# Gated linear attention with two expert layers: the order of clamps, clears and loads around the first chunks

## What was changed

On the sync queue, the loads of v for chunks 0 and 1 are added (they were on ScalarE's queue), and the third f load comes ahead of the second q and k. VectorE clamps the first pair of f, then clears PSUM and the state, then makes the first trailing part, and only then clamps the second pair. The clearing of `row` goes to GpSimd, which no longer waits for the zeroed buffers. ScalarE puts the two logarithms of the second pair behind the factors of chunk 0. In chunk 0 of the loop the third trailing part comes right behind the masking of the scores. In the loop the clamps stand at odd chunks n, for pair (n + 7) / 2, where they stood at even n for pair (n + 6) / 2.

```diff
             load_f(1)
+            load(sp, "v", 0)
+            load_f(2)
             load(sp, "q", 1)
             load(sp, "k", 1)
-            load_f(2)
+            load(sp, "v", 1)
...
-            pool.wait_ge(zero_ok, 8)
+            pool.memset(row[96:P], 1.0).then_inc(set0, 1)
+            pool.wait_ge(set0, 4)
...
-            def softplus(m):
+            def raised(m):
                 f = flat(f_ring[m % RING])
                 act.wait_ge(clamped, m + 1)
                 act.activation(f, f, ACT.Exp, scale=-1.0).then_inc(e_done, 1)
+
+            def logs(m):
+                f = flat(f_ring[m % RING])
                 act.wait_ge(e_done, m + 1)
                 if m >= 2:
                     act.wait_ge(sum_done, m - 1)
                 act.activation(flat(p_hi[m % 2]), f, ACT.Ln, bias=1.0).then_inc(p_high, 1)
                 act.wait_ge(p_high, m + 1)
                 act.activation(f, f, ACT.Ln, bias=1.0).then_inc(p_done, 1)
+
+            def softplus(m):
+                raised(m)
+                logs(m)
...
-            load(act, "v", 0)
-            load(act, "v", 1)
             act.sem_inc(xt_kept, 1)
             softplus(0)
-            softplus(1)
+            raised(1)
             scales(0)
+            logs(1)
             scales(1)
...
-            dve.memset(a_sb[:], 0.0).then_inc(zero_ok, 1)
-            dve.memset(row[96:P], 1.0).then_inc(zero_ok, 1)
-            dve.memset(pair_bank[:], 0.0).then_inc(zero_ok, 1)
-            dve.memset(xy_bank[:], 0.0).then_inc(zero_ok, 1)
-            dve.memset(state[0][:], 0.0).then_inc(state_ready, 1)
-            dve.memset(state[1][:], 0.0).then_inc(zero_ok, 1)
-            dve.wait_ge(later_ok, 2)
-            dve.tensor_copy(later[:], ones_later[:]).then_inc(later_ok, 1)
             dve.wait_ge(ident_ok, 2)
...
-            dve.tensor_reduce(fold[:], ident[:].rearrange("p (j s) -> p s j", j=4), AX.X, ALU.add
-                              ).then_inc(select_ok, 1)
-            dve.wait_ge(zero_ok, 8)
-            dve.wait_ge(mask_ok, 2)
+            dve.wait_ge(later_ok, 2)
+            dve.tensor_copy(later[:], ones_later[:]).then_inc(later_ok, 1)
+            dve.memset(a_sb[:], 0.0).then_inc(zero_ok, 1)
...
             clamp(0)
+            dve.memset(pair_bank[:], 0.0).then_inc(zero_ok, 1)
+            dve.memset(xy_bank[:], 0.0).then_inc(zero_ok, 1)
+            dve.memset(state[0][:], 0.0).then_inc(state_ready, 1)
+            dve.memset(state[1][:], 0.0).then_inc(zero_ok, 1)
+            trailing_p(0)
             clamp(1)
-            trailing_p(0)
+            dve.tensor_reduce(fold[:], ident[:].rearrange("p (j s) -> p s j", j=4), AX.X, ALU.add
+                              ).then_inc(select_ok, 1)
+            dve.wait_ge(zero_ok, 7)
+            dve.wait_ge(mask_ok, 2)
+            scale(0)
             clamp(2)
             trailing_p(1)
-            scale(0)
             scale(1)
...
                 dve.copy_predicated(a_sb[:], mask, ps_a).then_inc(a_masked, 1)
+                if n == 0:
+                    trailing_p(2)
...
-                if n % 2 == 0 and n + 6 < N:
-                    clamp((n + 6) // 2)
-                if n == 0 or n % 2 == 1 and n + 5 < N:
+                if n == 0:
+                    clamp(3)
+                if n % 2 == 1 and n + 5 < N:
                     trailing_p((n + 5) // 2)
+                if n % 2 == 1 and n + 7 < N:
+                    clamp((n + 7) // 2)
```

More of the change, by code:

```diff
@@ L1094, in _ @@
             pe.wait_ge(later_ok, 3)
-            pe.wait_ge(zero_ok, 8)
+            pe.wait_ge(zero_ok, 7)
             pe.wait_ge(xt_zero, GR)
```

## What the kernel has to compute

```python
def _attn_ref(q, k, v, f_logit):            # B, H, S, D = 4, 8, 768, 48
    f = 1.0 / (1.0 + np.exp(-f_logit))
    for t in range(S):
        state = f[:, :, t, :, None] * state + np.einsum('bhd,bhe->bhde', k[:, :, t], v[:, :, t])
        y[:, :, t] = np.einsum('bhd,bhde->bhe', q[:, :, t], state)

x = attn_out.transpose(0, 2, 1, 3).reshape(B * S, H * D)     # 3072 x 384
x = _moe_ref(x, phi, w1, w2)      # soft routing to 32 slots, 8 experts 384 -> 1024 -> 384
return _moe2_ref(x, w_in, w_out)  # 384 -> 2048, exponential linear unit, -> 384
```

## Baseline

| what | value |
|---|---|
| median of 3 runs | 436.71 us (434.31 to 438.39) |
| profiled execution, its own time | 434.38 us |
| its span in the trace | 432.7 us |
| PE / DVE / ACT / POOL busy, share of the span | 90% / 68% / 50% / 12% |
| mean granted TensorE clock | 0.974 |
| PE busy in 0:10, 10:20, 20:30, 30:40 us | 0.00, 5.49, 5.91, 9.34 us |
| first chunk's state updates on PE start | 19.90 us |
| last chunk's x is copied | 149.49 us |

### Its profile

How to read it: one execution, slowest core, us unless ns; L and a number is a source line. 1 busy time by engine, 2 the same in 40 slices (tenths; PEclk the granted TensorE clock), 3 DMA queues, 4 the chain that set the end, 5 groups by cost and what they waited for, 6 DMA issues and landing times.

```text
span 432.7 us, 12677 instructions
## 1 busy us (share of the span) xinstructions
PE 391.2 (90%) x5243; PEld 341.4 (79%) x5243; DVE 294.1 (68%) x554; ACT 215.0 (50%) x388; POOL 51.3 (12%) x66
## 2 busy tenths in 40 slices
PE   0658898989999979995999999999999999999995
PEld 0546787877788833444899999999999999999995
DVE  7546677868765454218987877877777787777771
ACT  2845567777753211136554554544554554545441
POOL 3222222322222000026300000000000000000000
PEclk9969999999999969996999999999999999999999
DMA  9896899999997499990000200020020001002002
GB/s 185 183 226 145 212 243 239 275 257 254 229 255 210 145 425 421 405 366 8 2 0 2 73 2 0 0 73 0 0 73 0 0 28 45 0 1 74 0 2 73
DMA packets 101560, 55.46 MB, mean 128 GB/s; under 512 B 90400, under 2 KB 95520, under 8 KB 100640
## 3 DMA queue, kind: packets, MB, share of 16 engines
q1 hardware_dynamic: 76576, 50.44, 39.8%
q10 hardware_dynamic: 24960, 4.72, 5.7%
HBM read 50.38 MB, written 4.72 MB: 127 GB/s over the span
## 4 chain that ended last, share of the span: by engine, by line
PE 83%; DVE 7%; ACT 5%; issue 3%; DVEq 0%
PE xy_bank L1276 8%; PE bank L1276 7%; PE bank L1277 7%; PE bank L1278 7%; PE xy_bank L1278 7%; PE xy_bank L1277 7%; PE xy_bank L1019 5%; PE xy_bank L1010 3%; PE bank L979 3%; PE bank L971 3%; PE pair_bank L1000 3%; PE bank L1027 3%; PE bank L1254 2%; PE pair_bank L1254 2%; PE bank L984 2%
## 5 line engine op out<-in xcount | busy, mean ns | idle before, releaser
L921 DVE TENSOR_SCALAR g_e<-g_e 128x512 f32<-128x512 f32 x96 | 47.4, 494 | 44.6 <-ACT g_e L621 44.6
L1276 PE MATMUL bank<-w_hi,g_hi 128*128 128x384 f32 x192 | 65.1, 339 | 4.7 <-DVE g_lo L931 4.7
L931 DVE TENSOR_TENSOR g_lo<-g_sb,g_hi 128x512 fp32r<-128x512 f32 x96 | 65.5, 682 | 0.1
L1277 PE MATMUL bank<-w_lo,g_hi 128*128 128x384 f32 x192 | 65.3, 340 | 0.0
L1276 PE MATMUL xy_bank<-w_hi,g_hi 128*128 128x384 f32 x192 | 65.0, 339 | 0.0
L1278 PE MATMUL bank<-w_hi,g_lo 128*128 128x384 f32 x192 | 64.6, 336 | 0.0
L1278 PE MATMUL xy_bank<-w_hi,g_lo 128*128 128x384 f32 x192 | 64.5, 336 | 0.0
L1277 PE MATMUL xy_bank<-w_lo,g_hi 128*128 128x384 f32 x192 | 64.5, 336 | 0.0
L625 ACT ACTIVATE g_hi<-g_sb 128x512 fp32r<-128x512 f32 x96 | 60.0, 625 | 5.6 <-DVE g_sb L926 5.5
L621 ACT ACTIVATE g_e<-bank 128x512 f32<-128x512 f32 x48 | 28.6, 598 | 54.6 <-PE bank L1254 54.6
L621 ACT ACTIVATE g_e<-pair_bank 128x512 f32<-128x512 f32 x48 | 28.7, 597 | 47.8 <-PE pair_bank L1254 47.8
(11 more groups left out here) (169 smaller groups left out, 670.0 us busy)
## 6 DMA issues: line engine op xcount, KB each, us to landing
w_sb<-in_moe_w_dram SPq DMA_DIRECT2D x24, 512.0 KB, 5.3
w_sb<-in_moe_w_dram SPq DMA_DIRECT2D x16, 384.0 KB, 7.6
w_sb<-in_moe_w_dram SPq DMA_DIRECT2D x4, 1536.0 KB, 15.3
f_ring<-in_f_logit_dram SPq DMA_DIRECT2D x12, 384.0 KB, 5.2
v_ring<-in_v_dram ACTq DMA_DIRECT2D x24, 192.0 KB, 4.4
q_ring<-in_q_dram SPq DMA_DIRECT2D x24, 192.0 KB, 3.9
k_ring<-in_k_dram SPq DMA_DIRECT2D x24, 192.0 KB, 4.1
out_dram<-o_sb SPq DMA_DIRECT2D x6, 768.0 KB, 3.5
```

Of the source, the lines that this page charges most:

```text
L921: dve.tensor_scalar(g_e[r][:], g_e[r][:], -1.0, 0.0, ALU.add, ALU.min).then_inc(low_done, 1)
L931: dve.tensor_tensor(g_lo[r][:], g_sb[r][:], g_hi[r][:].bitcast(F32), ALU.subtract).then_inc(lo_done, 1)
L1276: pe.matmul(o, hi, w_hi[:, fc, :], start=fc == 0, stop=False)
L1277: pe.matmul(o, hi, w_lo[fc // (FC2 // 2)][:, fc % (FC2 // 2), :], start=False, stop=False)
```

## On the chip

Change in run time: -2.6%.

The kernel after takes 424.2 us (median), against 435.51 us for the kernel before in the same comparison: a ratio of 0.9738, 95% interval 0.9686 to 0.9791; the medians differ by 11.3 us. The two profiled executions took 423.9 and 434.38 us, with spans of 422.2 and 432.7 us.

The account below looks back on a forecast made before the run. Start bound by a latency chain across engines, the loop mostly by TensorE with pauses for that chain; 2.9 + 2.7 + 3.2 = 8.8 us off 436.71 gives 427.9, shaded to 428.5 us, range 424 to 433.

Parts of the forecast that it names:

- The start: Before chunk 0: clears and helper tiles, about 3.9 us, moved behind the first clamp start the chain about 2.9 us sooner.
- Chunk 0: Third trailing part right behind the masking starts near 22.6 us, not 25.34, cutting TensorE's 4.09 us idle; worth about 2.7 us.
- What the first chunks took back: Some saved time may turn into waits for q, k or decay rows; forecast shaded from 427.9 to 428.5 us.
- The loop's clamps: Later chunks: clamping a chunk sooner removes ScalarE's 1.14 us wait, three times in all; about 3.2 us.
- The later stages: After attention: their loads start when attention frees their space, so they were expected to move along; no size given.
- The way to the other side: v loads delay f, q, k; odd chunks' trailing part plus clamp delay VectorE's copy 0.5 us; about 441 us, slower 0.04.

## Review

### Why the prediction was right, and where its sizes were off

Forecast were 428.5 us (424 to 433) and faster; measured were 424.2 us against 435.51, at the lower end of the range. The direction and the three places were right, and the sum of 8.8 us was too small: the attention ended 10.9 us sooner in the trace. The main cause of the gain is that the chain clamp, exponential, logarithms, trailing part, sum, for which TensorE waits, was freed of work that had stood ahead of it on VectorE, and that in chunk 0 TensorE's clock, with its wait cut short, stayed at full rate. Put back alone, the start cost 4.9 us, the third trailing part 4.5 us and the loop's clamps 4.6 us (medians of 429.09, 428.71 and 428.84 us against 424.2), while the loads of v and f put back cost nothing that can be measured (424.37 us). By the ratios to the kernel before, run again beside each, the three lose 6.1 to 6.2 us each, so their sizes are known to one or two us only. They add up to more than 11.3 us either way. In the traces they move the last x copy by 2.88, 5.58 and 4.15 us, 12.6 together against 10.94 for the whole change. Part of the surplus is that what is put back also moves TensorE's short stalls in the first chunks, and with them the clock: with the third trailing part put back the clock fell a second time in chunk 2, with the clamps put back it fell in chunk 1, and in the kernel after it fell in neither.

**The start (forecast 2.9 us): 3.46 us.** The step held that data, landing near 5.6 us, would set the first clamp once the clears were behind it. It started at 5.03 us, behind VectorE's last helper without idle time, so the data was there sooner than the median landing time of 4.8 us after issue said. Of the 3.9 us of clears counted as moved behind the clamp, the clear of `row` (0.91 us) went to GpSimd instead. That v went out of the way played no part: with the v loads back on ScalarE's queue the first clamp came at 5.07 us, and with the old order on VectorE it came at 8.47 us whatever the loads.

**Chunk 0 (forecast 2.7 us): 4.96 us within the chunk.** This is the term that was mis-sized. The trailing part came at 18.87 us, right behind the masking, and the stretch from chunk 0's state updates to its sum fell from 6.77 to 3.76 us, 3.0 us, about as forecast; TensorE's wait for the part in it fell from 4.09 to 1.28 us. What the forecast left out is that the wait of 4.09 us also lowered TensorE's clock for what follows: from the sum to the x copy the granted clock was 0.50 before, which is 1.2 GHz, and 1.00 after, which is 2.4 GHz, and the same work took 4.63 and 2.68 us, another 1.95 us. With the trailing part back in its old place the stretch took 4.62 us at 0.50; with that late trailing part but 22 transposes filling TensorE's wait it took 2.67 us at 1.00. So the clock is shown to be the cause, and TensorE's idle time to be what lowered it here. The Trainium skill, page "TensorE: Matmul & The Clock Gate", section "Part 1: The HAM clock gate", has two clock levels, of which the half rate is the default that activity lifts; the trace agrees with the two levels, 0.50 and 1.00, and with the default in that the first sum's first matmuls in the kernel after, at 9.46 and 9.92 us, took 0.69 and 0.55 us, as at 0.50, where those at 20.20 and 20.45 us took 0.45 and 0.37 us at 1.00.

**What the first chunks took back (forecast: some of the gain, 0.6 us).** At chunk 1's x copy the lead had shrunk from 8.42 to 5.92 us. Inside chunk 1's scores TensorE stood 2.05 us with no engine, no semaphore and no load of data named to wait for, where the kernel before stood 0.62 us. By chunk 2 the lead was 7.56 us and by chunk 5 7.86 us, since the kernel before had such stalls later, 1.48 and 0.90 us in chunks 2 and 3, where the kernel after had 1.00 us more in chunk 1 and 0.67 us in chunk 3. They occur in the first pass over TensorE's loop of four chunks, in each kernel with one part put back too, partly at the same places and with other lengths. No run was made to find their cause, so it is not shown, but the traces point to TensorE's own instructions: the first four chunks of the seven traces have fourteen such stalls of 0.6 us or more, and each ends 1.3 to 1.7 us after the end of a packet of 16 KB on the DMA queue that the profile calls instruction. For the stall of 2.05 us that packet ran from 23.15 to 24.03 us, and TensorE went on at 25.48 us. What sets when such a packet is fetched stays open. Net, chunks 0 to 5 gave 4.4 us.

**The loop's clamps (forecast 3.2 us): 3.1 us.** The lead grew from 7.86 us at chunk 5 to 10.95 us at chunk 18. ScalarE's wait of 1.14 us for a clamp, which came back every four chunks, is gone, and with the clamps put back at even chunks it was there again three times and 3.1 us arose at those places. The waits of about 0.6 us between them cost nothing: with the clamps put back the lag was 3.07 us at chunk 11's x copy and 3.12 us at chunk 14's, with a wait of 0.63 us in between.

**The later stages (forecast: they move along).** They took 283.60 us after and 283.21 us before, so 0.4 us was lost there.

**The way to the other side.** That v on the sync queue delays f, q and k did not show: no clamp waited for data in the kernel after. That odd chunks with both the trailing part and the clamp hold up TensorE did not show either: from chunk 11's x copy to chunk 14's it takes 14.85 us (80.71 to 95.56), and 14.88 before.

### What to carry to other kernels

A wait of the matmul engine can cost more than its length: look at the granted clock in the stretch behind it, and price the work there at both levels. Here waits of 3.4 and 4.1 us cost it, and of those between 1.5 and 2.1 us some did and some did not. On an engine that runs in order, put whatever starts a chain across engines ahead of the clears and helpers that nobody needs yet, and fill the chain's passes on the other engines with them. A wait that returns in a loop is worth its length only where the chain of waits runs through it.

### What the runs showed of the hardware

TensorE's clock fell when TensorE stood idle, but the length of one wait does not tell by itself whether it falls. After waits of 4.09 and 3.42 us for the trailing part it was granted 0.50 throughout the stretch that followed. After 1.63 us (loads of v and f put back) the sum still ran fast, and over the stretch the mean was 0.59. After 1.28 us (the kernel after), and after 1.12 us behind 22 transposes, it stayed at 1.00. Behind the short stalls of the first chunks it fell to 0.50 after 1.77 us (third trailing part put back) and after 1.55 us (the loop's clamps put back), but stayed at 1.00 after 2.05 us (the kernel after) and after 1.48 us (the kernel before). What decides between these cases is not shown.

The granted clock reads 1.00 from the start of every trace, before TensorE has done anything. The first sums do not bear that out: in both kernels their first two groups of matmuls took 0.69 and 0.55 us, as at 0.50 in chunk 0 of the kernel before, and not 0.45 and 0.37 us as at 1.00 in chunk 0 of the kernel after. So where a trace begins, durations are the safer sign of the clock.
